# A dense layer whose ScalarE and VectorE chains of two neighbouring slices are interleaved

### Which function is being tuned?

```python
def _moe_ref(x, w_in, w_out):          # x 4608x512, w_in 512x2048, w_out 2048x512
    h = x @ w_in
    g = h * np.cos(h)
    return (g @ w_out).astype(np.float32)
# then, per row: logits = x @ w_gate + modality_bias[modality_id]; e_idx = argmax; ...
```

### What does the change do?

In each slice, ScalarE scales `h` of slice f ahead of the high part of g of slice f - 1 (before: behind it). VectorE makes the low part of slice f - 1 between the absolute value and the product with the cosine of slice f (before: at the head of slice f). VectorE adds the logits behind g instead of ahead of it, and TensorE does the gate product behind the output matmuls of its slice instead of ahead of them.

```diff
 # TensorE
                         for f in range(FT):
                             hidden(i, b, f, first)
-                            if not first and f in PRODUCT_AT:
-                                logit_product(i, PRODUCT_AT.index(f))
                             if f >= 2:
                                 outputs(i, f - 2)
                             elif not first:
                                 outputs(i - 1, FT - 2 + f)
                             if not first:
+                                if f in PRODUCT_AT:
+                                    logit_product(i, PRODUCT_AT.index(f))
                                 if f in TRANSPOSE_AT:
 # ScalarE
-                            if f:
-                                g_high(i, f - 1)
-                            elif not first:
-                                g_high(i - 1, FT - 1)
                             act.wait_ge(h_done, t + 1)
...
                             nc.scalar.activation(turns[f % 2][:, :], ps_h[bank(f)][:, :], ACT.Copy, bias=ROUND,
                                                  scale=1 / (2 * math.pi)).then_inc(scaled, 1)
+                            if f:
+                                g_high(i, f - 1)
+                            elif not first:
+                                g_high(i - 1, FT - 1)
 # VectorE
-                            if f:
-                                g_low(i, f - 1)
-                            elif not first:
-                                g_low(i - 1, FT - 1)
                             dve.wait_ge(scaled, t + 1)
...
                             nc.vector.tensor_scalar(bits, bits, 0x7FFFFFFF, None, ALU.bitwise_and).then_inc(angle_done, 1)
-                            if not first:
-                                if f == 1:
-                                    copy_x2(i - 1)
-                                if f in PRODUCT_AT:
-                                    add_logits(i, PRODUCT_AT.index(f))
+                            if f:
+                                g_low(i, f - 1)
+                            elif not first:
+                                g_low(i - 1, FT - 1)
+                            if f == 1 and not first:
+                                copy_x2(i - 1)
                             dve.wait_ge(cos_done, t + 1)
                             nc.vector.tensor_tensor(g[b][:, :], ps_h[bank(f)][:, :], angle[b][:, :], ALU.mult).then_inc(g_done, 1)
...
                                 if f in TRANSPOSE_AT:
                                     x2T_low(i, TRANSPOSE_AT.index(f))
+                                if f in PRODUCT_AT:
+                                    add_logits(i, PRODUCT_AT.index(f))
```

### What does the profiler show before the change?

How to read it: one execution, slowest core, us unless ns; L and a number is a source line. 1 busy time by engine, 2 the same in 40 slices (tenths; PEclk the granted TensorE clock), 3 DMA queues, 4 the chain that set the end, 5 groups by cost and what they waited for, 6 DMA issues and landing times. The chain is left out here.

```text
span 1849.9 us, 30187 instructions
## 1 busy us (share of the span) xinstructions
PE 1752.5 (95%) x9360; PEld 1440.0 (78%) x9361; DVE 1175.4 (64%) x1829; ACT 755.5 (41%) x1707; POOL 421.0 (23%) x544
## 2 busy tenths in 40 slices
PE   8999999997999999999999999999499999999997
PEld 7888888885778787787778787888378888888885
DVE  5888888885777787878787877776622222222222
ACT  5776776763444444444344444433111111111111
POOL 2222222212323232323232223200211122122111
PEclk9999999998999999999999999999799999999999
DMA  4434434432344444434343434300564115111510
GB/s 152 155 123 152 140 132 156 137 114 102 134 176 145 158 155 155 150 142 163 129 177 130 179 133 174 128 34 1 210 264 177 40 45 216 40 45 43 214 46 28
DMA packets 75948, 240.21 MB, mean 130 GB/s; under 512 B 9390, under 2 KB 9518, under 8 KB 70768
## 3 DMA queue, kind: packets, MB, share of 16 engines
q1 hardware_dynamic: 66928, 209.87, 31.8%
q0 software_dynamic: 8960, 29.63, 4.5%
HBM read 144.04 MB, written 96.21 MB: 130 GB/s over the span
## 5 line engine op out<-in xcount | busy, mean ns | idle before, releaser
L753 PE MATMUL ps_h<-x_hi,w_in_split 128*128 128x512 f32 x1152 | 383.7, 394 | 9.9 <-DVE x_lo L961 9.2
L766 PE MATMUL ps_y<-w_out_split,g_hi 128*128 128x512 f32 x1152 | 359.4, 393 | 6.4 <-DVE g_lo L975 3.6
L702 POOL TENSOR_TENSOR e_split<-e_split 128x512 fp32r<-128x512 f32 x128 | 165.5, 1293 | 539.5 <-ACT e_split L858 539.5
L852 ACT ACTIVATE angle<-angle,half_pi 128x512 f32<-128x512 f32 x144 | 104.3, 724 | 426.6 <-DVE angle L999 426.6
L766 PEld LDWEIGHTS ps_y<-w_out_split,g_hi 128*128 128x128 f32 x1152 | 216.1, 189 | 58.3 <-DVE g_lo L975 6.6
L753 PEld LDWEIGHTS ps_h<-x_hi,w_in_split 128*128 128x128 f32 x1152 | 217.2, 189 | 55.8 <-DVE x_lo L961 9.6
L766 PE MATMUL ps_y<-w_out_split,g_lo 128*128 128x512 f32 x576 | 225.5, 392 | 0.0
L753 PE MATMUL ps_h<-x_lo,w_in_split 128*128 128x512 f32 x576 | 225.2, 391 | 0.0
L1290 PE MATMUL ps_out<-w_sb,t_hi 128*128 x624 | 199.4, 400 | 1.8 <-DVE t_lo L1457 1.8
L975 DVE TENSOR_TENSOR g_lo<-angle,g_hi 128x512 fp32r<-128x512 f32 x144 | 143.2, 995 | 78.4 <-ACT g_hi L830 71.6
L1277 PE MATMUL ps_hid<-w_sb,r_hi 128*128 x624 | 176.1, 404 | 2.5 <-DVE r_lo L1437 1.7
(11 more groups left out here) (179 smaller groups left out, 2928.4 us busy)
## 6 DMA issues: line engine op xcount, KB each, us to landing
expert_weights_split<-e_split SPq DMA_DIRECT2D x128, 512.0 KB, 2.6
w_sb<-expert_weights_split SPq DMA_DIRECT2D x40, 1024.0 KB, 5.9
e_split<-in_moe_w SPq DMA_DIRECT2D x128, 256.0 KB, 2.6
vv<-in_v_pad SPq DMA_DIRECT2D x32, 640.0 KB, 3.9
place<-in_qk_t SPq DMA_DIRECT2D x16, 576.0 KB, 5.9
qk<-in_qk_t SPq DMA_DIRECT2D x16, 576.0 KB, 6.0
x_transposed<-room POOLq DMA_DIRECT2D x32, 288.0 KB, 5.6
x_rows<-place SPq DMA_DIRECT2D x9, 1024.0 KB, 5.1
```

Of the source, the lines that this page charges most:

```text
L702: nc.gpsimd.tensor_tensor(e_split[f % 2][:, 1, :], e_split[f % 2][:, 1, :].bitcast(F32), e_split[f % 2][:, 0, :].bitcast(F32), ALU.subtrac ...
L753: ins = nc.tensor.matmul(ps_h[bank(f)][:, :], w, x[:, c, :], start=(c == 0 and w is hi and x is x_hi[b]), stop=(c == KD - 1 and w is lo))
L766: ins = nc.tensor.matmul(ps_y[j][:, :], x, wout_s[:, f, s, :], start=(f == 0 and n == 0), stop=(f == FT - 1 and n == 2))
L852: nc.scalar.activation(angle[f % 2][:, :], angle[f % 2][:, :], ACT.Sin, bias=half_pi[:, 0:1], scale=-1.0).then_inc(cos_done, 1)
```

### How fast was the old version?

| | |
|---|---|
| median of 3 runs | 1847.93 us (1847.48 to 1848.31) |
| profiled execution, its own time | 1851.65 us |
| profiled execution, span | 1849.9 us |
| PE busy | 1752.5 us (95%) |
| PEld busy | 1440.0 us (78%) |
| DVE busy | 1175.4 us (64%) |
| ACT busy | 755.5 us (41%) |
| POOL busy | 421.0 us (23%) |
| mean granted TensorE clock | 0.982 |

### What did the forecast say?

The prediction took a loop between VectorE and ScalarE, not TensorE, to bound the dense stage. 8 blocks × (97.8 − 91.8 − 1.0) is 40 us saved, so 1808 us, range 1796 to 1832.

### Faster or slower?

Faster: a run takes 1.7% less time than it did.

The changed kernel takes 1816.64 us (median of 4 runs, 1816.41 to 1817.52) against 1848.12 us before: a ratio of 0.9827, 95% interval 0.981 to 0.9844. The profiled execution took 1817.52 us with a span of 1815.6 us, 34.3 us less than the span before; the mean granted clock is 0.983 against 0.982.

The account below looks back on a forecast made before the run.

Parts of the forecast that it names:

- the loop and not TensorE was the bound before: Dense stage: a VectorE-ScalarE loop sets the pace, a plain slice's turn 5.45 us against TensorE's own slice of 5.44 us.
- The loop after: VectorE's loop per slice: falls to about 4.0 us, from four steps 2.3, 0.8 to 1.0 and 0.7.
- TensorE would be the bound after: Dense stage: VectorE's extra jobs fit within TensorE's 5.44 us slice; a block is 91.8 us plus 1 us left.
- the slack: Per slice, between the new wait's chain and TensorE's matmuls: 1.3 us, covering the choice and not quite the count.
- The tie to the next slice's sum: A slice's low part waits for the next slice's hidden sum: 3.8 to 4.1 us, against 5.44 of matmuls in hand.
- the way to a slower kernel that was named: GpSimd's subtractions stretch the tie over 1.8 us; TensorE waits 0.5 us in 128 slices, 64 us, 1872 us; slower 0.06.
- A lower granted clock under fuller load: Whole kernel: a lower clock as engines are more fully loaded could take back 5 to 15 us.
- the first term of the sum: Dense stage: 8 blocks × (97.8 − 91.8 − 1.0) is 40 us saved.
- The product's place: TensorE idles mostly before the gate product, 2.08 us in one case; moving it gives its operand 2.7 us more.

### Why the gain came, and why it was smaller than forecast

**The main cause.** The gain comes from VectorE's loop, which set the length of a block in the dense stage: g, wait for ScalarE's high part, low part, four steps, wait for ScalarE's cosine. Moving g's low part into the cosine's wait, with ScalarE's scaling moved ahead of the high part, takes the exchange for the high part out of that loop, and the rest of the loop is shorter than TensorE's work. The six blocks that can be compared, each counted from one choice of experts to the next, fell from 96.5 to 91.7 us on average, 28.9 of the 34.3 us of the profiled span. With only VectorE's low part moved the kernel took 1819.4 us, with both chain moves 1817.0 us and with the whole change 1816.6 us; with only the gate product and the logits' addition moved it took 1850.6 us, 3.6 us more than the 1847.0 of the kernel before in the same rounds. VectorE's half alone leaves an exchange in the loop (VectorE waits 1.2 us for a scaling that stands behind the high part), but its loop of 5.0 us already fits under TensorE's slice of 5.44. ScalarE's half alone made the kernel slower, 1867.9 against 1848.3 us: where the scaling has to wait for TensorE, the high part waits behind it, and VectorE, whose low part still comes first, with both; its wait for the high part grew from 63.2 to 106.3 us (450 to 1200 us).

**That the loop and not TensorE was the bound before** was forecast, and held. Cutting a GpSimd subtraction, whose overlap had stretched g's low part from 0.69 to 1.01 us and more, from 512 to 32 columns took the kernel to 1812.0 us in its old order (part of the low weights is left out there, so it is a probe and no cure).

**The loop after** was put at 4.0 us (four steps, low part, g), and held: in a slice of the changed kernel's trace it takes 3.8 us from the start of the first step (1102.97) to the end of g (1106.79).

**That TensorE would be the bound after** was forecast, and held. Its own work was put at 91.8 us a block (the rows gave at most 92.3, and no reason was given for the 0.5 less), and 1 us was left for stalls, because the slack would cover the choice of experts and not quite the count. With the new order and the same GpSimd subtraction cut to 32 columns all blocks took 91.25 to 91.28 us; the changed kernel's took 91.3 to 92.6, so the stalls were 0.4 us on average and not 1. Nor do they come from the count: they lie almost wholly in the two blocks with the end of the loop's body in them (92.1 and 92.6 us) and in one more (91.6), while the other three, each with a choice and a count, took 91.26 to 91.29. The Trainium skill (Perfetto Trace Analysis, Identifying the Most-Contended Engine) holds that a matmul busy share is a poor measure of headroom and that the weight loads' share is better. The trace agrees: a block before showed PE busy 93.3 us for work that fits in 91.3, while its weight loads were 75.0 us before and 75.4 after, 77 to 78% of a block before and 81 to 82% after.

**The tie to the next slice's sum** is what the change adds: the low part of a slice now waits until TensorE has summed `h` of the next. From that sum to the end of the low part it was priced at 3.8 to 4.1 us, against 5.44 of matmuls in hand. In the same slice of the trace it is 3.8 us (1102.14 to 1105.90). It grows by 1.0 us where GpSimd splits the next block's rows (in 31 slices the third of VectorE's four steps takes 1.72 to 1.73 us in place of 0.69), and even there TensorE hardly waits: 4.3 us in all over the stage, 3.6 of them in the first block and 0.7 behind a loop's end. So the way to a slower kernel that was named, this tie stretched by over 1.8 us in 128 slices, did not come about.

**A lower granted clock under fuller load** was named as what could take back 5 to 15 us; no row stood behind that figure. It did not come: the mean went from 0.982 to 0.983, and both windows of two blocks show 1.00 before and after.

**The step that failed is the first term of the sum**: eight blocks alike, each 97.8 us against 91.8 of TensorE's work and 1.0 of stalls, hence 8 x 5.0 = 40 us. They were not eight alike. In the last stretch GpSimd has no weights left to split after its first 19 us or so: there g's low part takes 0.69 instead of 1.01 us, a plain slice's loop 5.12 us instead of 5.45, and the stretch already ran in 91.95 us, so that only 0.7 us could be won where 5.0 were forecast. That the six blocks gained 4.8 us each, close to the 5.0, is in part luck. The 97.8 us were read from one block, and that was a long one: blocks before were 95.0 to 98.0 us, 96.5 on average, so the block before was put 1.3 us too long; the block after, 91.8 + 1.0 = 92.8 against 91.7 measured, was put 1.1 us too long, and the two errors nearly cancel. The terms as measured: 4.8 up to the first choice, 6 x 4.8 = 28.9, 0.7 in the last, in all 34.4 us in the traces where 40 was forecast; the timed medians differ by 31.5 us, as the profiled execution before lay 3.5 us above its median and the one after 0.9. The time, 1816.6 us, lies in the range of 1796 to 1832.

**The product's place** was forecast to matter, though it had no term of its own: TensorE's idle time was put mostly ahead of the product, and the move was to give it 2.7 us more. That idle time was there (19.7 of the 25.4 us of TensorE's waits from 450 to 1200 us), but it only showed the loop's lag: with the product moved alone it turned up at other places, and with the product left in place and the chains moved the kernel took 1817.0 us, as good as the whole change.

**What the prediction did not price** is how close the balance was. A plain slice's loop took 5.45 us and TensorE's slice 5.44. The 0.3 us by which GpSimd stretched the low part was what kept VectorE from ever catching up after its extra jobs. This part of the last stretch, in the kernel before, shows the loop without GpSimd:

```profile
1216.33 0.72 ACT L852 ACTIVATE angle<-angle,half_pi 128x512 f32<-128x512 f32 x1 [2.52 <-DVE angle L999]
...
1217.09 0.69 DVE L1006 TENSOR_TENSOR angle<-ps_h,angle 128x512 f32<-128x512 f32 x1 [0.79 <-ACT angle L852]
...
1217.81 0.63 ACT L830 ACTIVATE g_hi<-angle 128x512 fp32r<-128x512 f32 x1 [0.76 <-DVE angle L1006]
...
1218.35 0.58 ACT L844 ACTIVATE turns<-ps_h 128x512 f32<-128x512 f32 x1
...
1218.47 0.69 DVE L975 TENSOR_TENSOR g_lo<-angle,g_hi 128x512 fp32r<-128x512 f32 x1 [0.70 <-ACT g_hi L830]
...
1219.08 0.42 DVE L987 TENSOR_SCALAR turns<-turns 128x512 f32<-128x512 f32 x1
...
1222.21 0.69 DVE L1006 TENSOR_TENSOR angle<-ps_h,angle 128x512 f32<-128x512 f32 x1 [0.79 <-ACT angle L852]
```

From one g (1217.09) to the next (1222.21) it takes 5.12 us, with both exchanges still in it. Each of two moves was enough: the exchange out of the loop, or GpSimd's overlap out of it; the two together (1812.8 us) gave no more than the second alone (1812.0 us).

### What carries over to other kernels?

When two engines hand work to and fro inside a loop, compare the loop's length with the slice of the engine that should be the bound; a loop that is only as long can never win back what occasional extra jobs cost it, and those jobs then appear in full as waits of the other engine at places that have nothing to do with the cause. Fill the wait that the loop has to have with the previous slice's last step on the engine that waits, and change the partner's order only together with it: here VectorE's half alone gave most of the gain, and ScalarE's half alone made the kernel 1.1% slower. Price a stage from several of its blocks, the last one too, before multiplying.

### What did the runs show of the hardware?

**VectorE beside GpSimd.** g's low part, whose two inputs both lie in SBUF, took 0.69 us alone. In the kernel before it took 0.94 to 1.37 us in 104 of the 111 slices in which one of GpSimd's subtractions ran beside it. In the changed kernel it never overlaps (0.68 us on average over all 144), and the stretch moved to other steps: the third, also with two SBUF inputs, averages 0.92 us and reaches 1.73, and the first takes 0.87 to 1.15 instead of 0.43 us in 14 slices. The second step, with one input in PSUM, stayed at 0.69 us in all 144 slices of both kernels, also in the ten before in which GpSimd ran beside it for 0.59 us or more. The Trainium skill (SBUF — State Buffer, Who interferes with whom) says that a VectorE instruction with two SBUF inputs contends with a GpSimd instruction that reads SBUF; the traces agree for the low part and the third step, and the second step, with one, was left alone. Two SBUF inputs are not the only case, though: the first step has one, and before the change it took 1.49 to 1.52 us in place of 0.43 in 22 slices, each time beside GpSimd's splitting of the rows. Moving an instruction thus moves the collision, and it costs only where the loop is the bound.

**The end of a loop's body.** The block loop runs two blocks per turn. At its back edge, which is passed twice, VectorE stands still for 2.92 and 2.84 us in the kernel before and 2.57 and 3.12 us after, with no releaser in the profile. The second of each:

```profile
915.51 0.69 DVE L975 TENSOR_TENSOR g_lo<-angle,g_hi 128x512 fp32r<-128x512 f32 x1 [2.84 <-issue]
```

```profile
893.30 0.43 DVE L983 TENSOR_SCALAR turns<-turns 128x512 f32<-128x512 f32 x1 [3.12 <-issue]
```

Before, the two blocks with a back edge in them were some 2 us longer (98.0 and 97.9 against 96.0). With the change they are 0.8 and 1.4 us longer (92.1 and 92.6 against 91.3), and with GpSimd's subtraction cut as well they are not longer at all (91.28 us). No run took the loop away, so that the gap makes those blocks longer is read from where it stands, and the cause of the gap itself stays open.
